# A second residual buffer in a routed expert layer, and q and k requested one pair earlier

**Profiler page.** One profiled execution on the slowest core, in us unless ns is written; L12 is line 12 of the kernel. 1 busy time (PEld: TensorE's weight loads), 2 busy tenths in 40 slices (PEclk: granted clock), 3 DMA queues, 4 the chain that ended last, 5 costly groups with the idle time before them and its releaser, 6 DMA issues.

```text
span 842.7 us, 13965 instructions
## 1 busy us (share of the span) xinstructions
PE 727.1 (86%) x5110; PEld 504.1 (60%) x5111; DVE 262.4 (31%) x684; ACT 261.1 (31%) x711; POOL 139.0 (16%) x144
## 2 busy tenths in 40 slices
PE   6999999999998927687876048999999999999994
PEld 3666666666663324454554046867777776868672
DVE  3677576776762370212112250100000000001010
ACT  4656556666564501222222201111111111111110
POOL 3122122211210020212122000111111111111110
PEclk9999999999998967988889557999999999999998
DMA  5245556466416000587824321111018751000100
GB/s 117 46 107 163 136 147 187 100 179 160 110 58 228 1 4 3 204 324 293 331 85 182 113 115 38 37 37 37 25 54 329 289 194 37 30 32 32 37 25 12
DMA packets 103434, 97.77 MB, mean 116 GB/s; under 512 B 71576, under 2 KB 76248, under 8 KB 103392
## 3 DMA queue, kind: packets, MB, share of 16 engines
q1 hardware_dynamic: 96640, 86.62, 32.2%
q0 software_dynamic: 5344, 10.55, 4.0%
q10 hardware_dynamic: 1408, 0.04, 0.1%
HBM read 89.78 MB, written 11.90 MB: 121 GB/s over the span
## 4 chain that ended last, share of the span: by engine, by line
PE 77%; DMA 7%; DVE 6%; SPq 4%; issue 4%; ACT 1%; POOLq 0%; POOL 0%; DVEq 0%
PE out_ps L1295 17%; PE pS L1282 14%; PE out_ps L1143 6%; PE out_ps L1326 5%; PE pS L1087 5%; PE ring L1282 5%; DMA probs<-x_mid,next_ids 4%; PE ring L1117 4%; PE pS L1225 2%; PE ring L1253 2%; DMA w<-in_k_dram 2%; PE ring L1069 2%; PE pS L1103 2%; PE ring L1154 2%; PE pS L1248 2%
## 5 line engine op out<-in xcount | busy, mean ns | idle before, releaser
L1295 PE MATMUL out_ps<-w,probs 128*128 128x512 f32 x352 | 154.7, 592 | 0.0
L1282 PEld LDWEIGHTS pS<-probs,w 128*128 128x128 f32 x1056 | 123.8, 195 | 11.5 <-issue 10.1
L1282 PE MATMUL pS<-probs,w 128*128 128x128 f32 x1056 | 124.0, 278 | 1.0 <-ACT probs L710 1.0
L1295 PEld LDWEIGHTS out_ps<-w,probs 128*128 128x128 f32 x352 | 65.2, 190 | 73.7 <-issue 73.7
L746 ACT ACTIVATE probs<-pS 128x256 f32<-128x256 f32 x66 | 25.3, 383 | 236.1 <-PE pS L1282 236.1
L652 ACT COPY pT<-ring 128x512 f32<-128x512 f32 (+3 forms) x128 | 59.7, 493 | 69.0 <-PE ring L1117 56.7
L1045 DVE TENSOR_SCALAR pT<-out_ps,this_gate 128x512 f32<-128x512 f32 x22 | 16.5, 750 | 191.1 <-PE out_ps L1295 191.1
L572 POOL DMA_INDIRECT probs<-x_mid,next_ids x34 | 34.1, 1002 | 223.3 <-PE ring L1253 131.5
L678 ACT ACTIVATE probs<-pS,nmax 128x128 f32<-128x128 f32 (+3 forms) x128 | 66.4, 528 | 2.3 <-DVE nmax L863 2.3
L863 DVE TENSOR_REDUCE nmax<-pS 128x2 f32<-128x256 f32 (+1 forms) x64 | 52.6, 821 | 41.0 <-PE pS L1091 41.0
L1143 PE MATMUL out_ps<-pT,w 128*64 128x128 f32 (+2 forms) x960 | 64.2, 265 | 0.8 <-DVE w L853 0.8
(11 more groups left out here) (193 smaller groups left out, 833.1 us busy)
## 6 DMA issues: line engine op xcount, KB each, us to landing
w<-in_moe_w_dram SPq DMA_DIRECT2D x128, 512.0 KB, 6.8
w<-in_q_dram SPq DMA_DIRECT2D x32, 128.0 KB, 4.8
w<-in_k_dram SPq DMA_DIRECT2D x32, 128.0 KB, 4.0
w<-in_v_dram SPq DMA_DIRECT2D x32, 128.0 KB, 2.4
x_mid<-x SPq DMA_DIRECT2D x8, 512.0 KB, 3.3
probs<-x_mid,next_ids POOLq DMA_INDIRECT x34, 3.3
w<-in_q_dram SPq DMA_DIRECT2D x16, 32.0 KB, 4.6
w<-in_k_dram SPq DMA_DIRECT2D x16, 32.0 KB, 4.1
```

What stands on the lines that cost most here:

```text
L1282: last = nc.tensor.matmul(h_ps[f // 2][:, f % 2 * U:(f % 2 + 1) * U], w1_sb[n][:, c, f * P:(f + 1) * P], xT[:, c, :], start=c == 0, stop=c ...
L1295: last = nc.tensor.matmul(y_ps[:, :], hT[:, f, :], w2_sb[n][:, f, :], start=f == 0, stop=f == FC - 1)
```

**Timings so far.**

- measured, median of 3: 843.03 us
- profiled execution, its own time: 844.47 us
- its span: 842.7 us
- TensorE matmul busy: 727.1 us, 86%
- VectorE busy: 262.4 us
- ScalarE busy: 261.1 us
- GpSimd busy: 139.0 us
- granted TensorE clock, mean: 0.927
- granted clock, 310 to 380 us and 380 to 450 us: 0.80 and 0.88
- matmul busy in those two stretches of 70 us: 50.67 and 54.30 us

**Reference program.**

```python
def attention(q, k, v, M_prev, z_prev, beta):
    scores = scale * np.matmul(q, k.transpose(0, 1, 3, 2))      # causal
    local = np.matmul(softmax(scores), v)
    q_p = phi(q)
    mem_out = einsum(q_p, M_prev) / (einsum(q_p, z_prev)[..., None] + 1e-06)
    return g * mem_out + (1 - g) * local

def first_layer(x, w_skip, w_gate, w1, w2):
    do_compute = x @ w_skip > 0
    xc = x[do_compute]
    e_idx = np.argmax(xc @ w_gate, axis=1)
    for e in range(8):
        mask = e_idx == e
        h = np.maximum(xc[mask] @ w1[e], 0.0)                  # 512 -> 1024
        y[mask] = gate_w[mask, None] * (h @ w2[e])             # 1024 -> 512
    out[do_compute] = xc + y

def second_layer(x, expert_emb, tau, w1, w2):
    # cosine logits of x and expert_emb over tau, argmax, gate
    out[mask] = gate_w[mask, None] * (np.maximum(x[mask] @ w1[e], 0.0) @ w2[e])
```

**Patch.** A buffer `xnext` and a semaphore are added. VectorE copies the gathered rows to `xnext` as soon as they have been loaded, ahead of its wait for the second product, and moves `xnext` to `xres` after the result. In TensorE's and ScalarE's order, the turned hidden values now come ahead of the turned result (TensorE) and ahead of the copy of the turned rows (ScalarE). In attention, q and k of pair p + 3 are requested in turn p, and v of pair p + 1.

```diff
--- before.py
+++ after.py
@@ -185,6 +185,7 @@
         gates = [pr[:, at0 + C + MAXUS[0] + 1:at0 + C + 2 * MAXUS[0] + 1], gates1[:, :]]
         yrow = flat[:, 0:C]
         xres = flat[:, C:2 * C]
+        xnext = flat[:, 2 * C:3 * C]
         t_flat = t_both[:, :, :, :, :].rearrange("p t i h d -> p (t i h d)")
         xTr = t_flat[:, 0:2 * C].rearrange("p (a c) -> p a c", a=2)
         lgT = pr[0:EW, 2 * C:4 * C].rearrange("p (a n) -> p a n", a=2)
@@ -304,6 +305,7 @@
         y_done = [sem(f"y_done{n}") for n in range(2)]
         y_kept = [sem(f"y_kept{n}") for n in range(2)]
         x_copied = sem("x_copied")
+        x_shifted = sem("x_shifted")
         y_stored = [sem(f"y_stored{n}") for n in range(2)]
         next_set = [sem(f"next_set{n}") for n in range(2)]
         this_set = [sem(f"this_set{n}") for n in range(2)]
@@ -427,8 +429,8 @@
 
             load_qk(0)
 
+            load_qk(1)
             load_v(0)
-            load_qk(1)
             load_v(1)
 
             def load_mz(p):
@@ -440,6 +442,8 @@
 
             sp.wait_ge(zeros_made, 1)
             load_mz(0)
+            sp.wait_ge(turned, 3)
+            load_qk(2)
 
             def store_pairs(p):
 
@@ -452,16 +456,16 @@
 
             for p in range(NP):
 
-                if p + 2 < NP:
-                    sp.wait_ge(turned, 3 * p + 3)
-                    load_qk(p + 2)
+                if p + 3 < NP:
+                    sp.wait_ge(turned, 3 * (p + 1) + 3)
+                    load_qk(p + 3)
                 if p + 1 < NP:
                     if p:
                         sp.wait_ge(mem_done, 2 * p)
                     load_mz(p + 1)
-                if p + 2 < NP:
-                    sp.wait_ge(valued, 2 * p + 2)
-                    load_v(p + 2)
+                if 1 <= p and p + 1 < NP:
+                    sp.wait_ge(valued, 2 * p)
+                    load_v(p + 1)
                 if p % 2 == 1 and p > 1:
                     store_pairs(p - 3)
                 if 0 < p <= FIRST_PARTS:
@@ -729,11 +733,11 @@
                         for g in range(2):
                             act.wait_ge(hidden[0], u * 2 + g + 1)
                             nc.scalar.activation(h_row[:, g * (F // 4):(g + 1) * (F // 4)], h0_ps[g], ACT.Relu).then_inc(relued[0], 1)
-                        act.wait_ge(x_turned[0], u + 2)
-                        keep_turned_x()
                         for g in range(2):
                             act.wait_ge(h_turned, u * 2 + g + 1)
                             nc.scalar.copy(hT0[:, 2 * g:2 * g + 2, :], hT0_ps[g].rearrange("p (c n) -> p c n", c=2)).then_inc(hT_kept, 1)
+                        act.wait_ge(x_turned[0], u + 2)
+                        keep_turned_x()
                         keep_turned_y(u)
 
                         act.wait_ge(y_done[0], u + 1)
@@ -995,6 +999,8 @@
                 nc.vector.tensor_copy(next_ids[:, :], ids[l][:, 2:3]).then_inc(next_set[l], 1)
                 if l == 0:
                     nc.vector.tensor_copy(xres[0:UNIT[0], :], xrow[0:UNIT[0], :]).then_inc(x_copied, 1)
+                    dve.wait_ge(x_copied, 1)
+                    dve.sem_inc(x_shifted, 1)
 
                 dve.wait_ge(xrow_loaded[l], 32)
                 nc.vector.tensor_copy(next_ids[:, :], ids[l][:, 3:4]).then_inc(next_set[l], 1)
@@ -1016,19 +1022,23 @@
                         nc.vector.tensor_copy(this_gate[half, :], gates[0][half, ds(u, 1)])
                         nc.vector.tensor_copy(this_ids[half, :], ids[0][half, ds(u + 1, 1)]).then_inc(this_set[0], 1)
                         dve.wait_ge(this_set[0], u + 1)
+
+                        dve.wait_ge(x_shifted, u + 1)
+                        dve.wait_ge(xrow_loaded[0], (u + 2) * 16)
+                        nc.vector.tensor_copy(xnext[half, :], xrow[half, :]).then_inc(x_copied, 1)
                         dve.wait_ge(y_done[0], u + 1)
                         dve.wait_ge(y_moved, u + 1)
                         nc.vector.tensor_tensor(y_high, y_ps[half, :], y_high, ALU.add).then_inc(y_folded, 1)
 
                         dve.wait_ge(y_turned, u + 1)
                         dve.wait_ge(y_squared, u + 1)
-                        dve.wait_ge(x_copied, u + 1)
                         dve.wait_ge(y_folded, u + 1)
                         nc.vector.scalar_tensor_tensor(yrow[half, :], y_high, this_gate[half, :], xres[half, :],
                                                        ALU.mult, ALU.add).then_inc(y_kept[0], 1)
 
                         dve.wait_ge(y_kept[0], u + 2)
-                        nc.vector.tensor_copy(xres[half, :], xrow[half, :]).then_inc(x_copied, 1)
+                        dve.wait_ge(x_copied, u + 2)
+                        nc.vector.tensor_copy(xres[half, :], xnext[half, :]).then_inc(x_shifted, 1)
 
                         dve.wait_ge(xrow_loaded[0], (u + 3) * 16)
                         nc.vector.tensor_copy(next_ids[:, :], ids[0][:, ds(u + 4, 1)]).then_inc(next_set[0], 1)
@@ -1310,13 +1320,13 @@
 
                     pe.wait_ge(xrow_loaded[0], (u + 2) * 16)
                     turn_unit()
-                    turn_y(u)
                     for g in range(2):
                         pe.wait_ge(relued[0], u * 2 + g + 1)
                         for i in range(2):
                             last = nc.tensor.transpose(hT0_ps[g][:, i * P:(i + 1) * P],
                                                        h_row[:, (2 * g + i) * P:(2 * g + i + 1) * P], ident[:, :])
                         last.then_inc(h_turned, 1)
+                    turn_y(u)
 
                     pe.wait_ge(y_kept[0], u + 1)
                     for f in range(FC // 2):
```

**Predicted.** A loop through nearly every engine was taken to bound each 13.4 us unit of the first expert layer. From 843 us, 26 us there (26.5 waits, 5 clock, 6 back) and 2 us in attention came off: 815 us, range 804 to 829.

**Effect.** The edit saved 4.1% of the run time.

The kernel after takes 808.79 us (median of 4 runs, 806.44 to 810.62) against 843.67 us for the kernel before beside it: ratio 0.9586, interval 0.9556 to 0.9615, or 34.9 us less. The profiled execution of the kernel after was its fastest (806.44 us, span 804.7 us), so the traces differ by 38.0 us of span, 3 us more than the medians. Two of the ten executions of the kernel with the earlier requests of q and k alone took 985.8 and 1398.11 us, and the median and ratio given for it leave these two out.

The account below looks back on a forecast made before the run.

Parts of the forecast that it names:

- The waits: First expert layer: TensorE's 26.5 us wait for gathered rows disappears in most units, 120.8 us becoming 94.3 us.
- new loop over gather, scatters and VectorE: First expert layer: gather, two scatters and VectorE's scatter wait; contended 5 us transfers leave about 0.7 us a unit.
- The clock: First expert layer: idle time seems to cost TensorE speed; recovering half of 1.7 us in six units gives 5 us.
- Contention: First expert layer: weight loads start closer together and contended transfers of 5 us in the new loop cost 6 us.
- the way to 848 us: Gathers and scatters beside weight loads slow to twice 5 us and late v loads stall attention 3 us; slower 0.03.
- Attention: Attention: earlier q and k requests remove perhaps 2 us of TensorE's 12.0 us waits; most of the start-up wait remains.
- The feared stall for v: Attention: v, now asked for later, stalls it by 3 us, part of the slower case of about 848 us.

**Why the prediction was right, and where its sizes were off.**

I had forecast 815 us, range 804 to 829, with faster as the likely case; 808.79 us was measured.

- **The main cause of the measured outcome is the second residual buffer.** It takes the gather of the next rows off the end of each unit's loop. With the buffer alone the kernel took 813.71 us beside 845.1 us, 31.4 of the whole change's 34.9 us. TensorE's waits for gathered rows fell from 26.5 to 9.4 us there, and to 10.3 us with the whole change.
- **The waits.** I said that TensorE's wait for gathered rows, 26.5 us, disappears in most units, and then gave 6 us back for contended transfers and a new loop over gather, scatters and VectorE: 20.5 us net. The trace has 17.9 us less idle time from the first to the last second-layer product. The direction was right. The rest of the wait was larger than I allowed for because the four middle units are about as long as their weights take: 11.02 us each at 387 GB/s for 4.19 MB. The new loop is there too, at the ends: in the chain of waits VectorE is held by a scatter of 6.30 us near the start of the layer and by one of 6.64 us at its end. With half the weight bytes a middle unit took 9.95 us, and its trace shows the next gather held back behind the scatter of the logits; units without a load beside them took 8.96 us with TensorE always busy.
- **The clock was the term that was mis-sized.** I counted 5 us for it: half of the 1.7 us by which one unit's work behind the gather was longer than another's, in six units. The same 613 matmuls took 92.60 us at a granted clock of 0.89 before and 81.07 us at 1.00 after, 11.5 us. Before, the clock stood at 0.50, which is 1.2 of 2.4 GHz, from 355 to 361 us: it fell in a wait of 5 us for a gather and stayed down in the work behind it; after, it was 1.00 over the nine units, in which the longest wait for rows was 2.3 us. The Trainium skill, in TensorE: Matmul & The Clock Gate, section "What's actually happening", has the array's clock pass only half of its pulses after idle time and all of them after sustained work; the trace agrees, with 0.50 and 1.00 as the levels.
- **A higher clock alone brought nothing.** With the waits of the kernel before partly filled by 18 unused transposes a unit, the clock rose from 0.89 to 0.96 and the kernel took 843.94 us beside 845.1 us, ratio 0.9998, no difference. The first eight gathers took 31.9 us instead of 25.6 us and swallowed the gain. That the faster matmuls pay once the gather runs under them is my reading of this run beside the one with the buffer; no run has the buffer with the clock held down.
- **Contention.** I named it as what would cost something after the change, and as the way to 848 us if transfers slowed to twice 5 us. They did not: the longest gather or scatter in the chain of the kernel after took 6.64 us. The 848 us itself was not added up from terms. Contention was there before as well: weights are requested when a gather has landed, and the next gather comes behind them on the same engines. With half the weight bytes the kernel before took 833.28 us, 12.3 us less than 845.59 us beside it. The change still brought 30.5 us there (802.78 us), so contention adds about 4 of the 35 us. The Trainium skill, in DMA: Bandwidth & Descriptors, section "Issuing engines are not separate DMA queues", says that transfers started by different engines run on the same 16 DMA engines and interleave. The trace agrees: in the kernel after, gathers of 128 KB, started by GpSimd inside a weight load that SyncE had started, took 5.4 to 6.1 us, and one without a load beside it took 2.0 us in the kernel before.
- **The order of the turned values** (the turned hidden values ahead of the turned result and of the copy of the turned rows) I did not price in the forecast. Alone it measured 844.09 us beside 845.1 us, ratio 0.9993 (0.9975 to 1.0011), nothing: TensorE then only waited longer for the gather, 28.9 us. What it adds beside the buffer stays open: about 1 us by the timed ratios, within their intervals. The profiles differ by 5 us (10.75 against 10.15 us a unit), but the first is the slowest execution of the kernel with the buffer alone (816.55 us) and the second the fastest of the kernel after (806.44 us).
- **Attention.** I gave 2 us for the earlier q and k. Alone, these requests made 841.74 us of 845.1 us, ratio 0.9973 (0.9950 to 0.9996), and in that trace attention ended 2.0 us sooner; in the trace of the whole change it ends 3.3 us sooner, and the 4.6 us of waits for k after the start-up one are gone. The feared stall for v did not show.
- **A term that I left out.** From the last second-layer product to the first turned rows of the second layer the kernel after needs 50.38 us, not 53.80 us. Before, the last gather of 5.04 us started after the last result, with the last unit's logits held up behind it. Now it is the scatter of the result, 6.64 us beside a weight load, that delays the last unit; without that the gain would have been larger.

In sum, the trace has 38.0 us less where my terms, 20.5, 5 and 2 us, made 27.5, rounded to 28. The clock adds 6.5 us to what I gave, the end 3.4 us, attention and the router after it 1.3 and 1.4 us, the rest of the kernel 0.5 us, and the idle time takes 2.6 us off. The medians lie 3 us closer than the traces, so 815 us became 808.79 us. The idle time that I counted too high made up for part of the clock that I counted too low.

**What to carry to other kernels.**

When a loop ends in a transfer that waits for a buffer, look at what holds the buffer: here one copy of 0.42 us, placed behind the result, kept a transfer of 2 to 5 us at the end of each of ten units. Ask of every later speed-up what shares its queue: when TensorE was sooner but the gather still stood behind a weight load, the time did not move. And when waits shorten, count the same matmuls at both clocks; here that was 11.5 us beside 17.9 us of idle time.

**What the runs showed of the hardware.**

- A gather of 64 rows of 2 KB took 2.0 to 2.4 us from its start with no weight load in flight, 2.5 to 5.04 us in the kernel before, where it started near the end of a load, and 5.4 to 6.1 us in the kernel after, where it starts well within one. Halving the load left it at 5.7 to 6.7 us in the kernel after (6.16 us at 360.99), as it still starts within the load; in the kernel before, where the half load is over by then, it took 2.0 to 2.9 us.
- The clock fell after shorter waits than I had thought, and not after each of them. In the kernel before with half the weight bytes it was 0.59 and 0.56 in the two stretches from 343 to 347 us, behind an idle time of TensorE of 2.19 us that ended at 341.99; behind one of 2.26 us that ended at 355.10 it stayed at 1.00. With waits of 2.3 us on average, the longest 2.8 us, the granted clock of its units was 0.91; in the kernel after, with six waits of at most 2.3 us, it was 1.00.
- The DMA engines kept 387 GB/s over 44 us of weight loads with gathers and scatters among them.
